# Value products of an attention pair, issued in three of its five steps instead of in all five

**Profile.** One profiled execution on the slowest core, in us unless ns is written; L12 is line 12 of the kernel. 1 busy time (PEld: TensorE's weight loads), 2 busy tenths in 40 slices (PEclk: granted clock), 3 DMA queues, 4 the chain that ended last, 5 costly groups with the idle time before them and its releaser, 6 DMA issues. The chain is left out here.

```text
span 1045.9 us, 20652 instructions
## 1 busy us (share of the span) xinstructions
PE 954.3 (91%) x6821; PEld 756.3 (72%) x6822; DVE 482.9 (46%) x1085; ACT 445.2 (43%) x869; POOL 318.8 (30%) x361
## 2 busy tenths in 40 slices
PE   2899779999999998999999999999369999999996
PEld 0355556666666666989898989898358787888874
DVE  7878467777776775521212121211771515511123
ACT  3667266676676764412121212121342525522233
POOL 5000066666666663202020202011412212221221
PEclk8999889999999999999999999999689999999999
DMA  7442633534525222200000000040073514521111
GB/s 220 159 167 105 200 87 87 160 83 101 136 57 155 71 58 58 71 31 1 31 0 30 0 27 3 20 171 20 11 263 129 199 50 133 202 93 40 40 37 30
DMA packets 109796, 92.42 MB, mean 88 GB/s; under 512 B 66685, under 2 KB 84221, under 8 KB 109759
## 3 DMA queue, kind: packets, MB, share of 16 engines
q1 hardware_dynamic: 106238, 81.19, 25.3%
q0 software_dynamic: 3520, 10.75, 3.1%
HBM read 71.58 MB, written 21.12 MB: 89 GB/s over the span
## 5 line engine op out<-in xcount | busy, mean ns | idle before, releaser
L474 POOL TENSOR_TENSOR prob<-t,rinv 128x576 f32<-128x576 f32 x128 | 144.1, 1147 | 194.2 <-DVE rinv L584 165.5
L808 POOL TENSOR_TENSOR hlo<-prod,hhi 128x384 fp32r<-128x384 f32 x48 | 49.0, 1022 | 255.6 <-ACT hhi L827 255.6
L561 DVE CUSTOM_DVE_ANT_1 t<-psS,bias_t 128x576 f32<-128x576 f32 x144 | 104.8, 761 | 22.0 <-issue 8.5
L503 ACT ACTIVATE t<-t,tmin 128x576 f32<-128x576 f32 x144 | 110.4, 769 | 7.6 <-DVE tmin L561 6.3
L866 DVE TENSOR_TENSOR prod<-left,psS 128x384 f32<-128x384 f32 x48 | 26.6, 554 | 157.2 <-PE psS L919 157.2
L1279 DVE TENSOR_TENSOR htl<-psTO,hth 128x512 fp32r<-128x512 f32 x42 | 28.9, 691 | 145.8 <-ACT hth L1157 145.8
L630 PE MATMUL psS<-k,q 64*128 64x288 f32 x512 | 83.5, 446 | 6.6 <-DVE tmin L561 5.3
L919 PE MATMUL psS<-xhi,whi 128*128 128x384 f32 x384 | 83.2, 337 | 2.2 <-DVE xhi L853 2.2
L919 PE MATMUL psS<-xhi,wlo 128*128 128x384 f32 x384 | 82.9, 337 | 0.0
L919 PE MATMUL psS<-xlo,whi 128*128 128x384 f32 x384 | 82.0, 335 | 0.0
L692 PE MATMUL psTO<-pt,vraw 128*64 128x320 f32 (+1 forms) x512 | 76.0, 418 | 1.4 <-ACT xT L519 0.7
(11 more groups left out here) (187 smaller groups left out, 1915.2 us busy)
## 6 DMA issues: line engine op xcount, KB each, us to landing
xT<-in_moe_w SPq DMA_DIRECT2D x56, 512.0 KB, 5.7
bias_scratch<-bias_t SPq DMA_DIRECT2D x12, 886.5 KB, 3.8
qraw<-in_q SPq DMA_DIRECT2D x64, 128.0 KB, 2.3
bias_t<-bias_scratch SPq DMA_DIRECT2D x16, 288.0 KB, 2.7
x_scratch<-x SPq DMA_DIRECT2D x18, 256.0 KB, 2.0
kraw<-in_k SPq DMA_DIRECT2D x32, 128.0 KB, 2.2
vraw<-in_v SPq DMA_DIRECT2D x32, 128.0 KB, 2.3
bias_t<-bias_scratch SPq DMA_DIRECT2D x16, 256.0 KB, 3.7
```

The source lines that it names most:

```text
L474: pool.tensor_tensor(prob[:, w, e * S:(e + 1) * S], t[:, w, e, :], rinv[:, w, e:e + 1].broadcast_to([P, S]), ALU.mult).then_inc(normed, 1)
L503: act.activation(t[:, w, e, :], t[:, w, e, :], ACT.Exp, bias=tmin[:, w, e:e + 1], scale=-1.0, accum_out=rsum[:, w, e:e + 1]).then_inc(expe ...
L561: dve.tensor_tensor_reduce(out=t[:, w, e, :].rearrange("p (j a) -> p a j", a=2), in0=psS[:, e, :].rearrange("p (a j) -> p a j", a=2)[:, :, ...
L808: pool.tensor_tensor(hlo[:, f, :], prod[:, f % 2, :], hhi[:, f, :].bitcast(F32), ALU.subtract).then_inc(h_lo, 1)
```

**Old kernel.**

| what | before |
|---|---|
| median of 3 runs | 1049.57 us |
| the profiled execution, its own time | 1047.77 us |
| its span | 1045.9 us |
| mean granted TensorE clock | 0.97 |
| TensorE busy, matmul | 954.3 us (91%) |
| VectorE, ScalarE, GpSimd busy | 482.9, 445.2, 318.8 us |
| span of 200.00 to 372.90 us: TensorE, VectorE, ScalarE, GpSimd busy | 161.25, 125.38, 121.19, 114.97 us |
| granted clock in that stretch | 1.00 |

**Computes.**

```python
B, H, S, D = 4, 8, 576, 64
scores = scale * np.matmul(q, k.transpose(0, 1, 3, 2)) + bias   # bias: [H, S, S], from a small MLP
scores = scores - np.max(scores, axis=-1, keepdims=True)
attn = np.exp(scores)
attn = attn / (np.sum(attn, axis=-1, keepdims=True) + 1e-09)
return np.matmul(attn, v)
```

**Change tried.** The table that says which value products go into which step (pairs back, group, key tiles) has three entries instead of five, and steps 0 and 3 have none. The products, their order within a group and the order of the groups stay.

```diff
-    MIX = {0: (1, 1, (0, 1)), 1: (1, 1, (2, 3)), 2: (1, 1, (4,)), 3: (0, 0, (0, 1, 2)), 4: (0, 0, (3, 4))}
+    MIX = {1: (1, 1, (0, 1, 2)), 2: (1, 1, (3, 4)), 4: (0, 0, tuple(range(QT)))}
     DONE = {2: (1, 1), 4: (0, 0)}
...
             def pair(n, par, first=False, last=False):
                 for qt in range(QT):
                     turn(n, par, qt, first and qt == 0)
-                    back, grp, tiles = MIX[qt]
                     if qt == 0 and not last:
                         pe.wait_ge(qk_in[1 - par], ((n + 1) // 2 + 1) * 16 * QK_LOADS)
                         for e in range(2):
                             pe.wait_ge(biased, (n * QT + qt + 2) * 2 + e + 1)
                             hold(pe, a.passed)
                             prep(n + 1, 1 - par, e)
-                    if not (first and back):
+                    if qt in MIX and not (first and MIX[qt][0]):
+                        back, grp, tiles = MIX[qt]
                         mix(n - back, 1 - par if back else par, grp, tiles)
...
             run_pairs(pe, pair)
-            for qt in range(3):
-                if qt == 0:
-                    pe.wait_ge(ptA_ok, PAIRS * QT)
-                    pe.wait_ge(ptB_ok, PAIRS * QT)
+            pe.wait_ge(ptA_ok, PAIRS * QT)
+            pe.wait_ge(ptB_ok, PAIRS * QT)
+            for qt in (1, 2):
                 mix(PAIRS - 1, 1, 1, MIX[qt][2])
```

**Effect.** Change in run time: +0.21%.

| | before | after |
|---|---|---|
| median of 12 runs each, side by side | 1048.88 us | 1050.37 us |
| ratio to before, 95% interval | | 1.0021 (1.0011 to 1.0031), about +2.2 us |
| the profiled execution, its own time | 1047.77 us | 1049.67 us |
| its span | 1045.9 us | 1047.9 us |
| mean granted TensorE clock | 0.970 | 0.968 |

The kernel became slower by 0.2%. The ratio is that of the means of the twelve runs (1050.58 and 1048.39 us), so it is a little larger than that of the medians. Here are the head of the page after and the row of busy engines from its first part.

What follows compares the result with a forecast made beforehand. The prediction took TensorE's waits, pair by pair, to bound the kernel: +0.1 us for each of 15 pairs (1.5 us) plus some 0.5 us for the last pair. It named 1051.0 us, 8 times in 10 between 1045.5 and 1055.5.

Steps and rivals of the forecast that it cites:

- Only waits of TensorE change: Whole kernel: no instruction added or removed, TensorE's work only reordered at full granted clock, so only its waits change time.
- From the turn of step 3 to the next prep: Pair's second stretch: TensorE waits for VectorE, 0.68 us before the prep; moving the first group's products into step 4 uses slack.
- From the prep to the turn of step 3: TensorE's order sets the pace: waits of 0.23 us (step 2) and about 0.25 us (turn) go, 0.6 us is added.
- The price of that emptying: Step 0: without products hiding the emptying of prepared q and k, the scores start late, 0.6 us of waiting.
- the small balance: Removed against added waits from prep to turn of step 3: +0.1 us for each of 15 pairs, 1.5 us.
- The last pair costs some 0.5 us more: Last pair: no scores between the turns of steps 3 and 4, so the fourth turn waits for normalisation, some 0.5 us.
- The rival: Step 0: emptying starts earlier, only 0.5 us of removed waits count, ending near 1043 us; faster by over 0.2% given 0.22.

**Why the prediction was near in time, and which of its terms were off.**

The main cause of the measured loss is the last pair of heads. A turn is TensorE's transposing of one step's normalised probabilities, and the prep its transposing of the next pair's q and k. With no later scores to compute in the last pair, the three tiles of products that stood between its last two turns had filled a wait for the last normalisation; put behind the last turn, they left TensorE idle for 1.85 us instead of 0.41 us, and the products still had to follow. With that pair alone put back as it was before, the kernel took 0.9997 times the time before (0.9986 to 1.0009) instead of 1.0021; with that pair alone changed, it took 1.0033 times (1.0019 to 1.0047).

- **Only waits of TensorE change, since the work stays and the clock is full.** Right for the work and for the trace of the change; the clock is taken up below. The matmul busy time moved by 0.5 us of 954, and the waits in a window of ten pairs' length were 10.4 us before and 10.2 us after.
- **From the turn of step 3 to the next prep, a chain on the other engines sets the pace, and the first group's products use slack there.** Right. Counted from the end of that turn, this part took 6.97 us before and 6.96 us after in the pair whose prep begins at 308.61 us before and at 310.10 us after (325.90 less 318.93; 327.29 less 320.33), while the wait ahead of the next prep shrank from 0.95 to 0.47 us; in none of the 13 inner pairs did it change by more than 0.03 us. With the first group alone moved, 13 inner pairs took 0.6 us longer in all, though in every second pair this part itself grew by 0.3 us.
- **From the prep to the turn of step 3, removed and added waits nearly cancel.** Right in kind: 10.32 us before (308.61 to 318.93), 10.23 us after (310.10 to 320.33), and 10.32 against 10.37 us in every second pair. The wait ahead of the scores of step 2 (0.23 us) and the one within the turn of step 3 (0.27 us) vanished, and TensorE now waited while ScalarE and VectorE emptied the prepared q and k out of PSUM. With one tile of products put back behind the prep, 13 inner pairs took 219.12 us instead of 222.98, so that wait was what had eaten the gain.
- **The price of that emptying, 0.6 us of waiting in each pair.** Mis-sized, and with it the sign of the small balance: ten such waits measured 4.7 us, 0.47 us each, and the inner pairs came out 0.02 us shorter each rather than 0.1 us longer. The forecast of 1.5 us of loss from them fell; the traces give 0.3 us of gain.
- **The last pair costs some 0.5 us more.** This is the term that failed, in its size. Its mechanism, a last turn that waits for its normalisation because no scores stand ahead of it, is what the trace shows. But the wait grew by 1.44 us, and the stretch from the last prep to the bilinear layer by 1.56 us, about three times the forecast. The forecast named no row for its 0.5 us, and the rows of before held the number: products of 1.52 us filled the time and 0.41 us was left over, together about the 1.85 us seen after.
- **A further price that the forecast did not have: the granted clock, which it put at full throughout.** In three of the four traces with the long wait, the sixteen matmuls behind it took 3.61 to 3.68 us instead of 1.95 us, and the stretch from the last prep to the bilinear layer took 38.29 to 38.57 us instead of 36.41 us. That adds about 2 us in such an execution. The measured 2.2 us lies between the 1.3 us that the trace of the change itself gives (1.56 less 0.29) and the 3.3 us or so that it would give with the slow products. Where the clock falls in a timed run was not recorded, but the clock of each whole run was: its mean over the runs was 0.9646 to 0.9656 in the four kernels with the long wait, and 0.9668 to 0.9679 in the kernel before and in the one with the last pair put back. The 3.68 us at half clock would lower it by 0.0018 (an estimate: 1.84 us of 1049), so a fall in many of the timed runs is likely; it is not shown.
- **The rival, that the emptying would start earlier as nothing delays ScalarE and VectorE any more.** It did not. ScalarE began to empty the first head 1.22 us after the prep began (311.32 less 310.10), and before it had been 0.71 us (309.32 less 308.61). In both cases that is 1.40 us after the end of the turn ahead of the prep, since ScalarE first does a copy and an exponential that the turn releases; the prep itself had moved closer to the turn. So the wait stayed.

The forecast's own terms, 1.5 and 0.5 us, add up to 2.0 us, which on the 1049.57 us of then makes 1051.6 us and not the 1051.0 us that it named. That the measured rise is 2.2 us is luck: the inner pairs were put about 1.8 us too high and the last pair 1.1 us too low, and the rest is about what the clock can have cost. The interval of the ratio, 1.0011 to 1.0031, also leaves open whether the loss is under or over 0.2%, the two outcomes to which the forecast gave nearly equal chances.

**What to carry to other kernels.**

When work is moved between the steps of a pipelined loop, write down for each step what other engine's work it covers, and price the peeled first and last turns by themselves: in the last pair there was nothing left to cover with, and here that one pair in sixteen outweighed all others. If steps are emptied, empty only those whose neighbours have no wait behind them; one tile of 0.6 us kept behind the prep was worth 3.9 us over 13 pairs. Where two chains run close beside each other, count on only part of the wait that is filled: here 0.30 us a pair came back where the waits had measured 0.47 us each, as the other chain came next.

**What the runs showed of the hardware that was not expected.**

A wait of 1.85 to 1.92 us in the midst of TensorE's work was followed, in three of four traces, by products at about half their speed. The windows of TensorE from 406.20 to 412.00 us, in the trace of the change and then in that of the last pair alone (length, busy time and matmuls, granted clock, DMA share, GB/s):

```profile
406.20:412.00 5.80, 4.99 (x46) 1.00 0.02 3
```

```profile
406.20:412.00 5.80, 5.33 (x30) 0.50 0.01 3
```

The granted clock of 0.50 is the lower of its two levels, 1.2 GHz instead of 2.4, and the sixteen matmuls take 3.68 us in place of 1.95. The fall came in three of four traces with the long wait and in neither of the two with a wait of 0.41 us in that place; in the kernel before, a clock of 0.84 and 0.81 shows later, from 410 to 420 us, behind the wait of 2.21 us for the bilinear layer's cast. Two of the experiments' traces have a fall there too; the other two, and that of the change, do not. So behind a wait of less than 2 us TensorE lost nearly the length of the wait once more in some executions and not in others; that the wait brings the fall is suggested by these counts and not shown. The Trainium skill, "TensorE: Matmul & The Clock Gate", section "What's actually happening", says that the lower rate is the default and that activity lifts it. The traces agree in part: the clock was 0.50 behind the wait in the second window, and 1.00 from 150 to 370 us, whose waits are at most 1.0 us; the change's own trace kept 1.00 behind the same wait.
